# Attention and two gated MLPs on one core: windows of 128 by 128 replaced by blocks of 48 queries and 56 keys, loops unrolled

**Trace summary.** How to read it: one execution, slowest core, us unless ns; L and a number is a source line. 1 busy time by engine, 2 the same in 40 slices (tenths; PEclk the granted TensorE clock), 3 DMA queues, 4 the chain that set the end, 5 groups by cost and what they waited for, 6 DMA issues and landing times.

```text
span 1015.1 us, 17461 instructions
## 1 busy us (share of the span) xinstructions
PE 989.4 (97%) x5794; PEld 927.1 (91%) x5808; DVE 538.3 (53%) x950; ACT 300.4 (30%) x916; POOL 274.8 (27%) x191
## 2 busy tenths in 40 slices
PE   6999999999999999999999999999999999999998
PEld 5878879999999999999999998989898989898897
DVE  6999994444344334334333347555555454545554
ACT  5998983111111111112112112222222121212131
POOL 5888889003003002012013563202010101111000
PEclk9999999999999999999999999999999999999999
DMA  8666751101001001001001001010101010100013
GB/s 190 140 142 148 151 113 51 63 0 63 0 1 63 1 0 63 1 0 41 0 0 41 0 1 41 1 42 0 41 0 41 0 41 0 41 0 0 0 62 124
DMA packets 84760, 43.34 MB, mean 43 GB/s; under 512 B 64000, under 2 KB 78848, under 8 KB 84736
## 3 DMA queue, kind: packets, MB, share of 16 engines
q1 hardware_dynamic: 84736, 43.00, 16.2%
HBM read 38.27 MB, written 4.72 MB: 42 GB/s over the span
## 4 chain that ended last, share of the span: by engine, by line
PE 89%; DVE 4%; issue 4%; ACT 2%; DMA 0%; POOL 0%; SPq 0%; DVEq 0%; ACTq 0%
PE bank L405 80%; PE bank L324 2%; PE bank L356 2%; PE bank L290 1%; DVE work L823 1%; PE bank L396 1%; PE bank L346 1%; PE bank L366 1%; DVE work L700 1%; PE bank L332 1%; DVE work L695 1%; DVE work L724 0%; DMA work<-in_k_dram 0%; ACT g_hi L654 0%; ACT work L557 0%
## 5 line engine op out<-in xcount | busy, mean ns | idle before, releaser
L405 PE MATMUL bank<-x_hi,w_hi 128*128 (+1 forms) x960 | 322.1, 336 | 8.3 <-DVE work L823 8.3
L405 PE MATMUL bank<-x_hi,w_lo 128*128 (+1 forms) x960 | 321.3, 335 | 0.0
L405 PE MATMUL bank<-x_lo,w_hi 128*128 (+1 forms) x960 | 321.1, 334 | 0.0
L651 ACT ACTIVATE work<-bank 128x384 f32<-128x384 f32 x168 | 82.5, 491 | 546.6 <-PE bank L405 546.6
L823 DVE TENSOR_TENSOR work<-work,bank 128x384 f32<-128x384 f32 x168 | 92.8, 552 | 284.7 <-ACT work L651 284.7
L835 DVE TENSOR_TENSOR work<-bank,work 128x384 f32 (+3 forms) x288 | 175.3, 621 | 70.6 <-PE bank L405 67.0
L826 DVE TENSOR_TENSOR g_lo<-work,g_hi 128x384 fp32r<-128x384 f32 x168 | 140.7, 837 | 97.4 <-ACT g_hi L654 97.4
L405 PEld LDWEIGHTS bank<-x_hi,w_hi 128*128 128x128 f32 x960 | 180.2, 188 | 12.2 <-DVE work L823 10.2
L900 POOL CAST w_hi<-w_raw 128x2048 fp32r<-128x2048 f32 (+1 forms) x13 | 28.9, 2227 | 569.6 <-PE bank L405 569.6
L405 PEld LDWEIGHTS bank<-x_lo,w_hi 128*128 128x128 f32 x960 | 180.2, 188 | 1.5
L405 PEld LDWEIGHTS bank<-x_hi,w_lo 128*128 128x128 f32 x960 | 180.2, 188 | 0.0
(11 more groups left out here) (90 smaller groups left out, 966.2 us busy)
## 6 DMA issues: line engine op xcount, KB each, us to landing
w_raw<-in_moe_w_out_dram SPq DMA_DIRECT2D x14, 512.0 KB, 5.0
work<-in_q_dram SPq DMA_DIRECT2D x32, 160.0 KB, 2.7
work<-in_k_dram SPq DMA_DIRECT2D x32, 160.0 KB, 3.3
work<-in_v_dram SPq DMA_DIRECT2D x32, 160.0 KB, 4.3
work<-in_v_dram SPq DMA_DIRECT2D x16, 288.0 KB
out_dram<-work SPq DMA_DIRECT2D x18, 256.0 KB, 2.0
w_raw<-in_moe_w_in_dram SPq DMA_DIRECT2D x8, 512.0 KB, 3.4
w_raw<-in_moe_w_gate_dram SPq DMA_DIRECT2D x6, 512.0 KB, 3.7
```

Source lines behind the costliest of these rows:

```text
L405: mm = pe.matmul(bank, a, b, start=(i == 0), stop=(i == len(steps) - 1))
L651: nc.scalar.activation(sig[:, f, :], h_bank[f][0][:, 0:NT], ACT.Sigmoid, scale=scale).then_inc(sig_ready, 1)
```

**Old kernel.**

| what | us |
|---|---|
| median of 3 runs | 1016.47 (1015.84 to 1016.58) |
| profiled execution, its span | 1015.1 |
| DVE, ACT, POOL busy over the span | 538.3, 300.4, 274.8 |
| 90 to 120 us: PE, DVE, ACT, POOL busy, of 30 | 28.58, 28.64, 26.91, 25.72 |
| 190 to 560 us: PE, DVE, ACT, POOL busy, of 370 | 370.00, 143.14, 60.37, 51.23 |
| 640 to 1015 us: PE busy, of 375 | 363.67 |
| chain: L290 x10 at 100.69 and, two units later, at 118.23 | 8.77 a unit |
| chain: groups 2 begin their long PE piece at 661.27, 712.71, 764.14 | 51.4 a group |
| granted clock of PE in every stretch | 1.00 (2.4 GHz) |

**Computes.**

```python
q_d = q.reshape(B, H, S // 4, 4, D).mean(axis=3)      # k_d, v_d likewise
out_up = np.repeat(sm_attn(q_d, k_d, v_d), 4, axis=2)
mask = np.abs(pos[:, None] - pos[None, :]) < 4
scores = np.where(mask, scale * q @ k.T, -1e9)
attn = exp(scores - max(scores)); attn /= attn.sum(-1) + 1e-9
x = (out_up + attn @ v), heads side by side           # 2304 x 512
x = (sigmoid(x @ w_gate) * (x @ w_val)) @ w_out       # inner width 1536
h = x @ w_in                                          # inner width 2048
out = (h * sigmoid(1.702 * h)) @ w_out2
```

**Modification.**

- Local attention works on twelve blocks of 48 queries with their 56 keys, two blocks to a PSUM tile of 112 columns a pair; queries of even blocks sit on partitions 0 to 47, those of odd ones on 64 to 111.
- The host hands in q and k with positions in the free dimension, v in the windows' layout with a column of ones, and each weight group in one piece.
- DVE subtracts the maximum for all blocks in one instruction and ACT takes one exponential for them. The weights are not multiplied; the column of ones gives their sum, and DVE multiplies the output by its inverse. PE then turns the output.
- Sums of four of q, k and v are made by POOL.
- Loops are unrolled; in the MLPs the order "first products of n, second products of n-1" also crosses group boundaries, and the first addition to y is a copy.

```diff
-                        mm = pe.transpose(bank[:, at:at + P], qk_in[i][:, w], ident)
...
-                        mm = pe.matmul(bank[:, j * 2 * P:(j + 1) * 2 * P], q_t[:, at:at + P], k_z[:, :, at:at + P],
-                                       start=False, stop=(j == 1))
...
+                            mm = pe.matmul(s_ps[64 * par:64 * par + QW, b, pair * GRP:(pair + 1) * GRP],
+                                           qk[u % QK_SLOTS][:, 0, QW * w:QW * (w + 1)],
+                                           kz[u % 2][:, :, QW * w:QW * w + KW],
+                                           start=False, stop=(pair == PB - 1))
...
+                        mm = pe.matmul(o_ps[64 * par:64 * par + QW, pair // PB, at:at + 2 * VC],
+                                       p_t[:, w, :], vw[u % 2][:, :, w, :], start=True, stop=True)
...
+            for i in range(UNITS - 1):
+                turn(i)
+                if i >= 1:
+                    turn_out(i - 1)
+                score(i + 1)
+                turn_pooled(i + 1)
+                weigh(i)
+                if i + 3 < UNITS:
+                    score_pooled(i + 3)
+                weigh_pooled(i + 1)
...
+            for n in range(1, NN):
+                first_products(n)
...
+                second_products(n - 1)
...
-                    e = nc.scalar.activation(prob[:, slot, n, :], banks[2 + half][:, j * P:(j + 1) * P], ACT.Exp,
-                                             bias=nmax[:, n:n + 1], scale=1.0, accum_out=sums[:, n:n + 1])
...
+                nc.scalar.activation(e[:, :, :], e[:, :, :], ACT.Exp, scale=SCALE).then_inc(exped, 1)
...
+            for i in range(UNITS):
+                copy_turned(i)
+                if i + 2 < UNITS:
+                    act.wait_ge(plus_ready_d, i + 2)
+                    exps_pooled(i + 2, range(3))
+                if i + 1 < UNITS:
+                    copy_turned_pooled(i + 1)
+                if i + 2 < UNITS:
+                    exps_pooled(i + 2, [3])
+                if i + 1 < UNITS:
+                    exps(i + 1)
+                    drain_pooled(i + 1)
...
+            def shift(u):
+
+                scores = s_ps[:, :, 0:PB * GRP].rearrange("p b (n k) -> p b n k", k=KW)
+                dve.wait_ge(scored, u + 1)
+                vec.tensor_reduce(nmax[:, :].rearrange("p (b n) -> p b n", b=2), scores, AX.X, ALU.max, negate=True
+                                  ).then_inc(maxed, 1)
...
+                vec.tensor_tensor(e[:, :, :].rearrange("p (b a) (n k) -> p b (a n) k", b=2, n=2), scores,
+                                  nmax[:, :].rearrange("p (b n) -> p b n", b=2).unsqueeze(3).broadcast_to([P, 2, 2 * PB, KW]),
+                                  ALU.add).then_inc(shifted, 1)
...
+                vec.tensor_tensor(o_tok[:, :, :].rearrange("p (b n) d -> p b n d", b=2), sums[:, :, :, 0:D],
+                                  inv[:, :].rearrange("p (b n) -> p b n", b=2).unsqueeze(3).broadcast_to([P, 2, 2 * PB, D]),
+                                  ALU.mult).then_inc(normed, 1)
...
+            for i in range(UNITS):
+                if i + 2 < UNITS:
+                    top_pooled(i + 2)
+                if i >= 1:
+                    add_levels(i - 1)
+                if i + 1 < UNITS:
+                    shift(i + 1)
+                normalise(i)
+                if i + 2 < UNITS:
+                    inverse_pooled(i + 2)
...
+                gp.tensor_tensor(half, fine[:, :, :, 0], fine[:, :, :, 1], ALU.add).then_inc(halved, 1)
...
+                gp.tensor_tensor(qkd[u % 2][:, :, :], coarse[:, :, :, 0], coarse[:, :, :, 1], ALU.add).then_inc(pooled, 1)
...
+                gp.tensor_tensor(pd[u % 2][:, :, :], pd[u % 2][:, :, :],
+                                 inv_d[0:HQ, :].unsqueeze(2).broadcast_to([HQ, 4, SD]), ALU.mult).then_inc(normed_d, 1)
...
+                if i + 1 < UNITS:
+                    normalise_pooled(i + 1)
+                if i + 3 < UNITS:
+                    pool_qk(i + 3)
+                if i + 1 < UNITS:
+                    sum_values(i + 1)
+                if 4 <= i < 4 + SPLITS:
+                    split_first(i - 4)
+                if i == 6:
+                    rest_tile(0)
+                if i == 10:
+                    rest_tile(1)
```

More of the change, by code:

```diff
@@ L89, in attention_mlp_kernel @@
[L89 to L128, removed]
@@ L156, in attention_mlp_kernel, with sems @@
[L156 to L167, removed]
+        def sems(name, n):
+            return [sem(f"{name}{i}") for i in range(n)]
@@ new lines, in attention_mlp_kernel @@
+        x_hi = place("x_hi", [P, KC, TOK], F32R)
+        x_lo = place("x_lo", [P, KC, TOK], F32R)
+        w_raw = place("w_raw", [P, W1])
+        w_hi0 = place("w_hi0", [P, W1], F32R)
+        w_lo0 = place("w_lo0", [P, W1], F32R)
+        held = top[0]
+        att = place("att", [P, KC, TOK])
+        w_hi1 = place("w_hi1", [P, W1], F32R, at=held)
+        w_lo1 = place("w_lo1", [P, W1], F32R, at=held + 4 * W1)
+        w_hi, w_lo = [w_hi0, w_hi1], [w_lo0, w_lo1]
+        base = top[0]
+        qk = [place(f"qk{i}", [P, 2, S]) for i in range(QK_SLOTS)]
@@ new lines, in attention_mlp_kernel @@
+        kz = [place(f"kz{i}", [P, 2, S + 2 * PAD]) for i in range(2)]
+        vw = [place(f"vw{i}", [2 * KW, 2, NWIN, VC]) for i in range(2)]
+        vf = place("vf", [HQ, FACTOR, 2, P])
+        e = place("e", [P, PAIRS, GRP])
+        p_t = place("p_t", [2 * KW, NWIN, QW])
+        o_tok = place("o_tok", [P, 2 * PAIRS, D])
+        pd = [place(f"pd{i}", [HQ, 4, SD]) for i in range(2)]
+        pd_t = place("pd_t", [HQ, 4, SD])
+        od = [place(f"od{i}", [P, SD]) for i in range(2)]
+        qkd = [place(f"qkd{i}", [P, 2, SD]) for i in range(2)]
@@ new lines, in attention_mlp_kernel @@
+        half_sum = place("half_sum", [P, S])
+        v_sum = [place(f"v_sum{i}", [HQ, 2, P]) for i in range(2)]
+        mask = place("mask", [P, 2 * PAIRS, KW], BF16)
+        edge = [place(f"edge{i}", [P, KW]) for i in range(2)]
+        ident = place("ident", [P, P])
+        ident_b = place("ident_b", [P, P], BF16)
+        small = place("small", [P, 6 * PAIRS + 22])
+        nmax, den, inv = (small[:, 2 * PAIRS * i:2 * PAIRS * (i + 1)] for i in range(3))
+        nmax_d, bias_d, den_d, plus_d, inv_d = (small[:, 6 * PAIRS + 4 * i:6 * PAIRS + 4 * (i + 1)] for i in range(5))
@@ new lines, in attention_mlp_kernel, with over @@
+        token = small[:, 6 * PAIRS + 20:6 * PAIRS + 22]
+        assert top[0] <= nc.sbuf_usable_end, top[0]
+        at = [base]
+        def over(name, shape, dtype=F32):
+            size = 4
+            for s in shape[1:]:
+                size *= s
+            at[0] += size
+            assert at[0] <= top[0]
+            return place(name, shape, dtype, at=at[0] - size)
+        g_hi = over("g_hi", [P, 2, FG, NT], F32R)
+        g_lo = over("g_lo", [P, 2, FG, NT], F32R)
+        sig = over("sig", [P, FG, NT])
@@ L172, in attention_mlp_kernel @@
-        x2hi_ready, x2lo_ready, x2_ready = sem("x2hi_ready"), sem("x2lo_ready"), sem("x2_ready")
+        y_ready, y_added = sem("y_ready"), sem("y_added")
+        x2hi_ready, x2_ready = sem("x2hi_ready"), sem("x2_ready")
         stored = sem("stored")
[L175 to L183, removed]
@@ L196, in _ @@
         def _(sp):
[L197 to L213, removed]
@@ new lines, in load_vw, with load_weights @@
+            def load_vw(u):
+                slot = u % 2
+                if u >= 2:
+                    sp.wait_ge(weighed, u - 1)
+                for h in range(2):
+                    rows = slice(h * KW, (h + 1) * KW)
+                    sp.dma_start(vw[slot][rows, h].rearrange("p w d -> p (w d)"), v_win[u, rows]
+                                 ).then_inc(vw_loaded[slot], 16)
+            def load_weights(g):
+                if g:
+                    sp.wait_ge(w_ready, g + (SPLITS - 1))
+                if g < G1:
+                    sp.dma_start(w_raw[:, :], w_one[g]).then_inc(w_loaded, 16)
+                else:
+                    sp.dma_start(w_raw[:, 0:W2], w_two[g - G1]).then_inc(w_loaded, 16)
@@ new lines, in _ @@
+            load_qk(0)
+            sp.wait_ge(zeroed, 1)
+            load_kz(0)
+            load_qk(1)
+            load_vf(0)
+            load_kz(1)
+            load_qk(2)
+            sp.wait_ge(zeroed, 2)
+            load_vw(0)
+            load_vw(1)
+            load_weights(0)
+            for i in range(-1, UNITS):
+                if i + 4 < UNITS:
+                    load_qk(i + 4)
+                if i + 3 < UNITS:
+                    load_kz(i + 3)
+                if i + 2 < UNITS:
+                    load_vf(i + 2)
+                if 2 <= i + 2 < UNITS:
+                    load_vw(i + 2)
@@ new lines, in score @@
+            def score(u):
+                pe.wait_ge(kz_loaded[u % 2], 32 * (u // 2) + 32)
+                pe.wait_ge(qk_loaded[u % QK_SLOTS], 32 * (u // QK_SLOTS) + 32)
+                if u >= 1:
```

(237 more changed lines are left out.)

895 lines of the change are left out of this document (284 added, 611 removed).

**After the run.** Change in run time: -2.2%.

| | before | after |
|---|---|---|
| median, us | 1016.53 (4 runs) | 992.63 (991.61 to 997.54, 4 runs) |
| ratio, 95% interval | | 0.9775 (0.9752 to 0.9798) |
| profiled execution: its time, its span | its span 1015.1 | 991.98, 990.2 |
| start of PE's first and last turning of the local weights (16 units) | 22.59, 151.77 | 24.40, 134.84 |
| a unit, the mean of the 15 steps between them | 8.61 | 7.36 |

The kernel became 24 us faster; 972 with a range of 958 to 990 was forecast. In the profiled executions, whose spans differ by 24.9 us, 16.9 us come before the last turning of the weights and 8.0 us behind it.

A forecast was written before the change was run, and what follows sets the result against it. No attention engine stood out; a ring of waits set 6.9 us a unit. From 1016.5 us it took 34 (attention) and 11 (group 2 boundaries), giving 971.5: predicted 972 us, range 958 to 990.

The forecast's parts named there:

- 34 us for that stage: Attention stage: 15 units at 6.9 us and a short tail start the MLP at about 123 us, not 157.
- The second MLP gains about 11 us: MLP group 2 boundaries: a group takes 51.4 us with 50.0 busy; 1.4 us times 8 is saved.
- The rounding that was said to hold PE: Group 2 boundaries: PE waits for sigmoid, product and rounding, as the last second product precedes the next first product.
- Straight-line code might slow PE: MLP: feeding unrolled code might cost 10 ns on some 4,600 matmuls, 46 us, giving 1018 us; slower had chance 0.04.
- PE 6.5, DVE 5.3, ACT 5.0 us a unit: Attention unit after the change: cost summed per engine from instruction times; DVE's and ACT's sums are given plus hand-overs.
- three engines at about 95% before: Attention stage before, 90 to 120 us: PE, DVE and ACT each about 95% busy, POOL 86%, a unit 8.77 us.
- POOL 5.1 us, and 6.6 in the eight units that also split weights: Attention unit after the change: POOL's cost, at 1228 ns for about 640 elements.
- 6.9 for all: Attention stage: each unit taken at 6.9 us rather than 6.5, because engines wait for one another.
- hand-overs in the ring of engines: Attention stage: engines wait for one another in a ring, so a unit takes 6.9 us rather than 6.5.
- Start-up stays near 18 us: Start of the kernel, before the attention units: claimed to stay near 18 us.
- The MLP begins at 123 us instead of 157: End of attention: start-up near 18 us, 15 units at 6.9 and a short tail; 34 us less.

**Why the prediction was wrong.**

The direction was right, and the size in the attention stage wrong: 972 us was forecast, with 958 to 990 as the range, and 992.6 measured, a gain of 24 us instead of 45. The gain has two causes. About 10 us come from the new order at the group boundaries of the second MLP: with the old order put back alone the kernel took 1004.6 us, and the part with the MLPs 9.5 us longer. About 15 us come from the attention stage, whose units take 7.36 us on average instead of 8.61, as the blocks of 48 by 56, with q and k handed in turned, leave each engine less to do (PE is busy 6.7 us a unit instead of 8.4, ACT 4.1 instead of 8.0). Fifteen units give 18.7 us; 1.8 go to a later start and about 2 to more attention work behind the last turning of the weights (PE's last transposes of local attention weights).

The forecast had 34 us for that stage, so 19 are missing. 6.9 of them lie in the units, where POOL, made to do the sums of four and two early remainders of x (the low part of the MLP's input, for the first two tiles) in program order, holds PE in two of them. 6.4 lie in the start, 2.5 in the attention work behind the last turning, and 3.4 in a wrong reading of where the MLP began before.

- "The second MLP gains about 11 us, since a first product now stands between." Near in size, and right that the order is what counts. The count was off: eight boundaries at 1.4 us were forecast, there are seven, six have the wait, and each cost 1.6 us. PE's waits there were 8.3 us in six boundaries before and none after; with the old order put back alone, the same 8.3 us in six came back. The reason was told in part only. The rounding that was said to hold PE takes DVE 0.56 us by itself; at these six boundaries it took 3.3 us, beside POOL's subtraction of 4.61 us for the weights of a later group. At the seventh, with the same order and no such work of POOL, it took 0.56 us and PE did not wait.
- "Straight-line code might slow PE." It didn't. A first MLP tile takes 12.48 us in the kernel after, 449 us for 36 tiles, the pace of before. The second takes 8.31 us a tile, 399 us for 48.
- "PE 6.5, DVE 5.3, ACT 5.0 us a unit." PE's is near: with POOL and the transfers made lighter, six of nine full units took 6.65 us, and the chain through them was PE's alone. DVE was busy 5.7 us a unit there and ACT 4.2, so one was put too low and the other too high; neither set the time. The forecast also read three engines at about 95% before; ACT was busy 26.91 of 30 us, 90%.
- "POOL 5.1 us, and 6.6 in the eight units that also split weights; 6.9 for all, as the engines wait for one another." This is the step that failed in the units. The items that it counts are sized right (5.0 us and 1.5 more for a split). It left out the remainders of x for the first two tiles, 3.43 us each, which the diff puts into that same list. POOL's normalising of the next pooled weights stands behind them, so both units took 10.06 us against 6.7. Twice 3.4 us over 15 units is 0.45 us, the size of the gap between 7.36 and 6.9; the thirteen other units took 6.95 us on average. With these remainders narrowed alone the kernel took 987.2 us (ratio 0.9707, 0.9691 to 0.9723, against 0.9775), 5.4 us less. That the thirteen other units came so near to 6.9 is in part luck: 0.4 us above 6.5 were allowed for hand-overs in the ring of engines, but with POOL and the transfers lighter the nine of them behind the fifth turning took 6.6 us, PE's own time.
- The forecast had no term for the transfers at all. A unit now moves 1.49 MB where it moved 1.25, in a shorter time: 225 GB/s between 30 and 60 us, against 145. The load of v for POOL's sum comes late by up to 1 us, and PE's pooled product follows POOL's sum of v by 0.1 us in most units. This is a small term as the kernel stands, and becomes the next limit when POOL's is lifted: with the remainders narrowed the wait for v grew from 4.4 to 9.6 us, and the nine units behind the fifth turning that have no remainder from 61.2 to 64.2 us. With v's windows not loaded alone the kernel took 990.2 us, with the weight splits narrowed alone 990.4, and those nine units 60.9 and 61.3 us. All these together, with the start reordered, gave 982.9 us, and 59.7 us for the nine.
- "Start-up stays near 18 us." This failed too. The first turning of weights came at 24.4 us, 6.4 us late. PE waits from 13 to 18.6 us for POOL, which normalises unit 0 as the last thing of its opening list, and works at 1.2 GHz (granted clock 0.50) from 16 to 28 us. With that one item moved to the front the first turning came 2.5 us earlier and the kernel took 990.7 us, a difference inside the interval. What makes up the rest of the 6.4 us stays open. The kernel before had its first turning at 22.6 us, so 18 was also a wrong reading of the start before.
- "The MLP begins at 123 us instead of 157." Counted back from the end with 848 us of products, it began at 138.8 us, and before at about 153.6, since by 157 its first tiles were under way. The miss of 19 us is made of 6.4 (start), 6.9 (units), 2.5 (more attention work behind the last turning) and 3.4 (the reading of before).

That the transfers, and not the length of POOL's list alone, kept the first four units at 6.65 to 7.65 us, between 24 and 54 us, where no weights are split, is not shown: it rests on POOL's waits in the trace and on runs whose effects are about 2 us each, with intervals that overlap the changed kernel's. The long units and the boundaries are shown with intervals that don't.

**What to carry to other kernels.**

When a change lightens the busy engines by moving work to the idle one, add up that engine's whole list, in program order, with the odd items that only some rounds have, and ask which later item of the list another engine waits for. One item of 3.4 us in front of it made its round 3.4 us longer, even where the average load is below the limit; of the 6.8 us for two such items 5.4 came back when they were narrowed. Then add the bytes a round moves and divide them by the new, shorter round. For a loop whose last stage of one group feeds nothing in the next, run the next group's first stage before it: that gave back 1.6 us at each of six boundaries. And when an engine waits longer for an instruction than that instruction usually takes, look at what ran beside it: the wait at these boundaries was there only where POOL split weights at the same time. Moving that split elsewhere is untested.

**What the hardware showed.**

DVE's subtraction g_lo, on 128 x 384 elements with both inputs in SBUF, takes 0.56 us, and 3.3 us where POOL's subtraction of 4.61 us had begun 1.7 us before it. DVE's product on as many elements, with one input in PSUM, took 0.55 to 0.56 us beside the same work of POOL. A tensor_scalar of DVE on 72 x 4 elements takes 0.17 us at the least; it took 2.40 us when it began at 76.10 us inside POOL's subtraction of 3.43 us, and ended 0.03 us behind that. In the attention stage it averaged 1.1 us. The Trainium skill, "SBUF — State Buffer", section "SBUF: two separate sides", calls the port pair that DVE and GpSimd share an exclusive lock, held for a whole instruction, which a DVE instruction in a two-port mode needs, and also one with two SBUF inputs beside a GpSimd instruction that reads SBUF. The trace agrees for the subtraction, and for the tensor_scalar as to the time; which mode DVE used there it doesn't show.

PE's clock went to half after short waits in some executions and not in others. In the kernel with the old order at the boundaries PE waited 1.99 us and then ran the pooled turning and the weighing at the doubled times below, start, us, what:

```profile
79.75 1.18 PE L295 MATMUL t_ps<-ident,pd 72*72 72x72 f32 x8 [1.99 <-POOL pd L693]
80.86 2.84 PE L309 MATMUL o_ps<-vw,p_t 112*48 112x130 f32 x24
```

Its granted clock was 0.50 (1.2 GHz) from 80 to 88 us:

```profile
80.00:84.00 4.00, 4.00 (x36) 3.38 (x36) 1.19 (x4) 1.66 (x4) 3.70 (x5) 0.50 0.50 153
84.00:88.00 4.00, 4.00 (x26) 3.24 (x23) 2.72 (x6) 0.77 (x3) 3.46 (x5) 0.50 0.61 155
```

The changed kernel has the same wait of 1.99 us before 79.63 us, and its granted clock stays at 1.00 from 78 to 82 us, with 0.69 and 1.54 us for the same work. The fall cost that execution 3.3 us over two units (11.5 and 8.5 us instead of 10.1 and 6.7). Why it falls in one and not in the other, no run here tells.
